# Blanking the routed list during attention: five transfers moved in the SyncE queue of a fused attention and mixture-of-experts kernel

## The chip, the core and the metric

The kernel runs on one core of one Trainium2 chip. A core has TensorE (PE, matrix products), VectorE (DVE), ScalarE (ACT), GpSimd (POOL) and SyncE (SP), and 16 DMA engines that move data between the chip's memories. Each engine works through its own instructions in order and waits on semaphores for the others. The metric is the device time of the core in microseconds (us). The kernel before takes 617.72 us (median of 3 runs, 617.22 to 617.89).

## The reference

Three stages in float32, each fed by the one before:

```python
def _attn_ref(q, k, v):                    # 2 batches, 8 heads, 576 positions, 64 wide
    scores = scale * np.matmul(q, k.transpose(0, 1, 3, 2))
    mask = (rel >= 0) & (rel < 64)         # each query sees 64 keys: its own and 63 before
    scores = np.where(mask, scores, -1000000000.0)
    attn = np.exp(scores - max); attn = attn / (sum + 1e-09)
    return np.matmul(attn, v)              # -> x, 1152 rows of 512

def _moe_ref(x, domain_probs, w1, w2):     # 4 experts, all rows through all of them
    for e in range(E):
        h = np.maximum(x @ w1[e], 0.0)     # 512 -> 1024
        out += p[:, e:e + 1] * (h @ w2[e]) # 1024 -> 512

def _moe2_ref(x, w_skip, w_gate, w1, w2):  # 8 experts, each row through one or none
    do_compute = (x @ w_skip) > 0
    e_idx = np.argmax(x[do_compute] @ w_gate, axis=1)
    ...                                    # y = gate * (relu(xc @ w1[e]) @ w2[e]), out = x + y
```

## The kernel before

**Tiles.** The 1152 rows are 9 tiles of 128. Attention works on a tile in four "pairs" of two heads. A pair takes one group of score products on TensorE (`ps_s<-kt,qz`, line 1198), a mask and a softmax on DVE and ACT, a transposition, and one group of value products (line 1246). Tile t needs its queries `qz`, its keys `kt` (both with three buffers) and its values `vt` (two buffers).

**Staging.** Attention of tiles 0 and 1 is a prologue. All later attention is dealt out by a table (`beside_first`) between the matrix products of dense expert 0, so TensorE alternates between the two without a pause: pairs of tiles 2 and 3 beside the first chunk of expert 0, 4 and 5 beside the second, 6 to 8 beside the third. A pair's value products come three steps behind its score products. TensorE's order is fixed: where it waits for one tile's keys, every matrix product behind it waits too. Dense experts 1, 2 and 3 follow, then the 8 routed experts.

**Weights.** All weights pass through a ring of four buffers, `raw`. ACT rounds a piece to a high part (`w_hi`), DVE or POOL takes the rest (`w_lo`), and only then is the piece's buffer free. In the last chunk of a dense expert, DVE has the four pieces of the next expert's w1 in its order at set places, ahead of the addition to `x` (line 1067) that gives TensorE its accumulator back.

**The routed list.** `x_sorted` is a list in device memory (HBM) of 9344 rows, 514 numbers (2056 bytes) each. Rows of `x` are scattered into it late in the kernel, at line 543 on POOL. Before that, every row is blanked: five transfers copy `xg`, a row of zeros with the id "nobody", over 16 rows per partition (four times) and 9 rows per partition (once). POOL waits for all five (`rows_blank`) ahead of its first scatter, DVE ahead of its first `dot`.

**SyncE's queue.** SyncE issues nearly all transfers, one behind the other, in the order of its code: for tiles 4 to 8 `load_keys(t)` (two query loads and one key load) and `load_values(t)` (two loads), then the router's weights, w1 and w2 of dense expert 1, w1 of routed expert 0 (`raw_b`), then the five blanks, and only then w1 of dense expert 2. `load_keys(t)` waits until the scores of tile t-3 are made, `load_values(t)` until tile t-2 is through its value products. TensorE waits once per tile for the keys (`keys_landed`), ahead of the first scores of the tile, and once for the values.

Of the kernel before, what the change touches and what calls it, by code (L numbers as in the profile page):

```python
# [13 lines left out]
P = 128  # L14
# [5 lines left out]
def build_block(nc, q, k, v, dp, w1, w2, w_gate_skip, w_rows, u1, u2, out):  # L20
# [4 lines left out]
    N, D = v.shape  # L25
# [9 lines left out]
    KEYS = P + WINDOW  # L35
    KC = D // P
    E1, _, F = w1.shape
    FC = F // P
    E2 = u1.shape[0]
# [12 lines left out]
    ROWS = E2 * LIST + P  # L52
    NOBODY = 1 << 14
    PACK = 32
    QUARTERS = 4
    assert RING == KC
    assert CHUNKS * CN == N and sum(n for _, n in FIRST_CHUNKS) == NT and ROWS % P == 0
    assert SEQ % WINDOW == 0 and HALVES == 2 and HD * 2 == P and WINDOW == HD

# [71 lines left out]
    BLANKS = 16  # L131
# [44 lines left out]
    with ExitStack() as ctx:  # L176
        def sb(name, shape, dt=F32, scope=ctx):
            return scope.enter_context(nc.sbuf_tensor(name, shape, dt))
# [4 lines left out]
        def sem(name):  # L183
            return ctx.enter_context(nc.semaphore(name))
# [51 lines left out]
        xg = sb("xg", [P, D + 2])  # L236
# [41 lines left out]
        x_sorted = nc.dram_tensor("x_sorted", (ROWS, D + 2), F32).ap()  # L278

        zeroed, zeroed_more = sem("zeroed"), sem("zeroed_more")  # L280
        masks_made, xg_clear, made = sem("masks_made"), sem("xg_clear"), sem("made")
# [21 lines left out]
        rows_blank, out_stored, listed = sem("rows_blank"), sem("out_stored"), sem("listed")  # L303
# [51 lines left out]
        def load_queries(engine, t, j):  # L355
            own = slice(HD * j, HD * j + HD)
            engine.dma_start(qz[own, t % 3, :, :, j, :].rearrange("p a s n -> p (a s) n"),
                             q[own, t].rearrange("p a (s n) -> p (a s) n", s=HALVES)).then_inc(keys_landed[t % 3], 16)

        @block.sync  # L360
        def _(sp):
            def weights(matrix, e, before=None, pieces=range(KC), ring=raw, landed=raw_landed):


                for i in pieces:
                    if before is not None:

                        sp.wait_ge(before[0], before[1] * KC + (i + 1))
                    dst = ring[:, i, :]
                    if matrix is w1 or matrix is u1:  # L370
                        src = matrix[bass.ds(e, 1), P * i:P * i + P, :].rearrange("e p f -> p (e f)")
                    else:
                        dst = dst.rearrange("p (j d) -> p j d", j=2)
                        src = matrix[bass.ds(e, 1), 2 * P * i:2 * P * i + 2 * P, :].rearrange("e (j p) d -> p (e j) d", p=P)
                    sp.dma_start(dst, src).then_inc(landed[i], 16)  # L375

            def store(t):

                sp.wait_ge(y_added, NT * (E1 - 1) + t + 1)
                if t == NT - 1:  # L380
                    sp.wait_ge(last_x_half, 1)
                sp.dma_start(out[P * t:P * t + P, :], x[:, t, 0:D]).then_inc(out_stored, 16)

            def load_keys(t):

                if t >= 3:

                    sp.wait_ge(scores_ready, PAIRS * (t - 2))
                b = t % 3
                for j in range(2):  # L390
                    load_queries(sp, t, j)
                sp.dma_start(kt[:, b].rearrange("p a n -> p (a n)"),
                             k[:, t].rearrange("p a n -> p (a n)")).then_inc(keys_landed[b], 16)

            def load_values(t):

                if t >= 2:

                    sp.wait_ge(pv_done, PAIRS * (t - 1))
                for half in range(HALVES):  # L400
                    n0 = P * t + WINDOW * (half - 1)
                    lo = max(0, n0)
                    sp.dma_start(vt[lo - n0:P, t % 2, half, :], v[lo:n0 + P, :]).then_inc(values_landed[t % 2], 16)

            sp.dma_start(kt[:, 0, :, WINDOW:KEYS], k[:, 0, :, WINDOW:KEYS]).then_inc(keys_landed[0], 16)
            load_queries(sp, 0, 0)
            load_values(0)
            load_keys(1)
            weights(w1, 0, pieces=(0, 1))
            load_values(1)  # L410
            weights(w1, 0, pieces=(2, 3))
            load_keys(2)
            load_values(2)
            load_keys(3)
            weights(w2, 0, (w1_split, 0))
            load_values(3)
            for t in range(4, NT):
                load_keys(t)
                load_values(t)
            sp.dma_start(w_route[:], w_gate_skip).then_inc(wr_landed, 16)  # L420
            weights(w1, 1, (w2_split, 0))
            weights(w2, 1, (w1_split, 1))

            sp.wait_ge(xt_split, NPAIR)
            weights(u1, 0, ring=raw_b, landed=third_landed)

            sp.wait_ge(xg_clear, 2)
            blank = x_sorted.rearrange("(p n) c -> p n c", p=P)
            for n0 in range(0, ROWS // P, BLANKS):
                n = min(BLANKS, ROWS // P - n0)  # L430
                sp.dma_start(blank[:, n0:n0 + n, :],  # L431
                             xg[:].unsqueeze(1).broadcast_to([P, n, D + 2])).then_inc(rows_blank, 16)
            with sp.Fori(2, E1) as e:
                weights(w1, e, (w2_split, e - 1))
                weights(w2, e, (w1_split, e))

            sp.wait_ge(w2_split, E1 * KC)
            sp.dma_start(route_rows.rearrange("p e d -> p (e d)"),
                         w_rows[0:E2, :].rearrange("e d -> (e d)").unsqueeze(0).broadcast_to([P, E2 * D])
                         ).then_inc(rows_landed, 16)  # L440
            sp.wait_ge(ys_gated, 1)
            sp.dma_start(y_gated[:], w_rows[E2, :].unsqueeze(0).broadcast_to([P, D])).then_inc(skip_landed, 16)
            for t in range(2 * CT):
                store(t)

            sp.wait_ge(h_ready, E1 * CHUNKS * FC + MORE_BLOCKS)
            weights(u2, 0, ring=raw_third, landed=third_landed)
            store(2 * CT)
            store(2 * CT + 1)

            sp.wait_ge(top_ready, DOTS)
            weights(u1, 1)
            store(2 * CT + 2)
            weights(u2, 1, (w2_split, E1), ring=raw_third, landed=third_landed)
            weights(u1, 2, (w1_split, E1 + 1))

            sp.wait_ge(listed, 16 * NT)
            sp.wait_ge(out_stored, 16 * NT)
            sp.wait_ge(xs_ready, 1)
            sp.wait_ge(xg_landed, 16)  # L460
            weights(u2, 2, ring=raw_more, landed=more_landed)
            with sp.Fori(3, E2) as e:
                weights(u1, e, (w1_split, e + (E1 - 1)))
                weights(u2, e, (w2_split, e + (E1 - 1)), ring=raw_more, landed=more_landed)
# [1054 lines left out]
```

## Time and profile before

| | before |
|---|---|
| median of 3 runs | 617.72 us |
| profiled execution, its own time | 622.71 us |
| span of its trace | 620.5 us |
| TensorE busy | 608.8 us (98%) |
| mean granted clock of TensorE | 0.995 |
| moved by DMA | 92.38 MB |

All stamps in the trace are microseconds from the start of the span. The profiled execution is one run and takes 4.99 us more than the median; 2.2 us of its time lie outside the span. The granted clock is a share of TensorE's full 2.4 GHz. Matmuls are pipelined, so the row of one lasts longer than the distance to the next. The page's table of busy tenths shows TensorE at 8 or 9 nearly everywhere, and the DMA engines at 9 in seven slices in the middle of the kernel, which is where the blanks lie.

### The profile page before, as it was taken

The page shows a single profiled execution, that of the slowest core. Times are in us where ns is not written, and L with a number is a line of the kernel's source. Part 1 is how long each engine was busy: PE and PEld are TensorE (multiplying, and loading weights), DVE is VectorE, ACT ScalarE, POOL GpSimd, SP SyncE. Part 2 cuts the span into 40 slices and gives each one's busy share as a digit, 9 for nine tenths or more (in the row PEclk, how much of TensorE's full clock was granted, in tenths as well). Part 3 has the DMA queues.
Part 4 walks back from the last instruction along what each step waited for, and adds up shares of the span by engine and source line. Part 5 has one row for each costly group of instructions (what it writes and reads, how often), then busy time and mean ns, then how long its engine had stood idle before and what let it go on. Part 6 is the DMA issues. An engine that isn't in the chain of part 4 may idle for free.

```text
span 620.5 us, 9575 instructions
## 1 busy us (share of the span) xinstructions
PE 608.8 (98%) x3339; PEld 541.6 (87%) x3340; DVE 329.2 (53%) x867; ACT 239.4 (39%) x509; POOL 79.1 (13%) x121
## 2 busy tenths in 40 slices
PE   8999999999999999899999999999999999999996
PEld 7889999898989898798989898989988888888885
DVE  5676556524512121551213457899889844671591
ACT  5764545422401011340202243211138754773681
POOL 6760000000000000000000000010122321231211
PEclk9999999999999999899999999999999999999999
DMA  8734133106999999440000413001477958594441
GB/s 278 253 105 123 48 107 129 44 1 188 274 196 233 225 266 239 163 135 0 0 0 0 135 43 128 34 35 58 166 254 277 389 161 279 175 366 110 141 173 22
DMA packets 48387, 92.38 MB, mean 149 GB/s; under 512 B 13105, under 2 KB 13617, under 8 KB 48224
## 3 DMA queue, kind: packets, MB, share of 16 engines
q1 hardware_dynamic: 44304, 84.51, 45.4%
q0 software_dynamic: 3376, 7.26, 4.5%
q8 instruction: 20, 0.33, 0.2%
q10 hardware_dynamic: 672, 0.15, 0.1%
q14 instruction: 15, 0.12, 0.1%
HBM read 66.24 MB, written 27.08 MB: 150 GB/s over the span
## 4 chain that ended last, share of the span: by engine, by line
PE 78%; SPq 13%; DMA 3%; DVE 3%; ACT 1%; issue 1%; POOL 0%; ACTq 0%; DVEq 0%; POOLq 0%
PE ps_h L1306 23%; PE ps_y L1306 22%; SPq L431 11%; PE ps_y L1395 10%; PE ps_h L1395 10%; DMA raw<-w 3%; PE ps_s L1198 2%; PE ps_o L1246 2%; SPq L375 2%; PE ps_s L1410 2%; PE ps_h L1186 1%; PE ps_h L1330 1%; PE ps_t L1216 1%; PE ps_t L1384 1%; DVE ps_o L1007 1%
## 5 line engine op out<-in xcount | busy, mean ns | idle before, releaser
L763 ACT ACTIVATE ht_hi<-ps_h 128x384 fp32r<-128x384 f32 (+1 forms) x104 | 48.6, 467 | 231.0 <-PE ps_h L1306 224.1
L1306 PE MATMUL ps_h<-xt_hi,w_hi_a 128*128 128x384 f32 (+1 forms) x400 | 130.4, 326 | 0.0
L1306 PE MATMUL ps_h<-xt_hi,w_lo_a 128*128 128x384 f32 (+1 forms) x400 | 129.4, 323 | 0.0
L1306 PE MATMUL ps_h<-xt_lo,w_hi_a 128*128 128x384 f32 (+1 forms) x400 | 129.3, 323 | 0.0
L1306 PE MATMUL ps_y<-w_hi_a,ht_hi 128*128 128x512 f32 x288 | 115.0, 399 | 2.1 <-DVE x L1067 2.1
L1306 PE MATMUL ps_y<-w_hi_a,ht_lo 128*128 128x512 f32 x288 | 113.2, 393 | 0.0
L1306 PE MATMUL ps_y<-w_lo_a,ht_hi 128*128 128x512 f32 x288 | 113.1, 393 | 0.0
L1043 DVE SCALAR_TENSOR_TENSOR ht_lo<-ps_h,ht_hi 128x384 fp32r<-128x384 f32 (+1 forms) x104 | 54.7, 526 | 100.2 <-ACT ht_hi L763 99.6
L1306 PEld LDWEIGHTS ps_h<-xt_hi,w_hi_a 128*128 128x128 f32 x400 | 75.4, 188 | 0.5 <-DVE ht_lo L1043 0.2
L1306 PEld LDWEIGHTS ps_h<-xt_lo,w_hi_a 128*128 128x128 f32 x400 | 75.4, 188 | 0.4
L1306 PEld LDWEIGHTS ps_h<-xt_hi,w_lo_a 128*128 128x128 f32 x400 | 75.3, 188 | 0.0
L1306 PEld LDWEIGHTS ps_y<-w_hi_a,ht_hi 128*128 128x128 f32 x288 | 54.6, 190 | 12.7 <-DVE x L1067 2.5
L1306 PEld LDWEIGHTS ps_y<-w_hi_a,ht_lo 128*128 128x128 f32 x288 | 54.5, 189 | 11.6
L1306 PEld LDWEIGHTS ps_y<-w_lo_a,ht_hi 128*128 128x128 f32 x288 | 54.5, 189 | 10.3
L543 POOL DMA_INDIRECT x_sorted<-x,dest x9 | 10.1, 1117 | 413.8 <-issue 375.4
L1067 DVE SCALAR_TENSOR_TENSOR x<-ps_y,probs_e,x 128x512 f32<-128x512 f32 x26 | 19.5, 750 | 71.0 <-PE ps_y L1306 71.0
L869 DVE TENSOR_TENSOR w_lo_a<-raw,w_hi_a 128x1024 fp32r<-128x1024 f32 x40 | 48.1, 1221 | 16.9 <-ACT w_hi_a L661 16.6
L661 ACT ACTIVATE w_hi_a<-raw 128x1024 fp32r<-128x1024 f32 (+1 forms) x50 | 48.8, 1002 | 9.5 <-DMA raw<-w 9.3
L688 ACT ACTIVATE prob<-prob,least 128x128 f32<-128x128 f32 x72 | 28.3, 394 | 31.6 <-DVE least L893 31.4
L869 DVE TENSOR_TENSOR hs_lo<-ps_s,hs_hi 128x512 fp32r<-128x512 f32 x24 | 16.5, 690 | 35.4 <-ACT hs_hi L661 35.4
L893 DVE CUSTOM_DVE_ANT_0 prob<-ps_s,mask 128x128 f32<-128x128 f32 x72 | 18.0, 287 | 15.2 <-PE ps_s L1198 14.8
L563 POOL DMA_INDIRECT out<-y_gated,own_ids x12 | 20.4, 1702 | 25.8 <-ACT y_gated L784 16.9
(194 smaller groups left out, 861.1 us busy)
## 6 DMA issues: line engine op xcount, KB each, us to landing
x_sorted<-xg SPq DMA_DIRECT2D x4, 4112.0 KB, 49.7
raw<-w SPq DMA_DIRECT2D x32, 512.0 KB, 4.5
raw<-u SPq DMA_DIRECT2D x28, 512.0 KB, 5.7
x<-u SPq DMA_DIRECT2D x24, 512.0 KB, 6.4
vt<-v SPq DMA_DIRECT2D x17, 256.0 KB, 2.9
raw_third<-u SPq DMA_DIRECT2D x8, 512.0 KB, 4.0
xg<-x_sorted POOLq DMA_DIRECT2D x12, 257.0 KB, 3.2
kt<-k SPq DMA_DIRECT2D x8, 384.0 KB, 4.3
```

The source lines that it names most:

```text
L375: sp.dma_start(dst, src).then_inc(landed[i], 16)
L431: sp.dma_start(blank[:, n0:n0 + n, :], xg[:].unsqueeze(1).broadcast_to([P, n, D + 2])).then_inc(rows_blank, 16)
L563: g.indirect_dma_start(out=out, out_offset=bass.IndirectOffsetOnAxis(own_ids[:, 0:1], 0), in_=y_gated[:], in_offset=None, bounds_check=N - ...
L661: return a.activation(dst, src, ACT.Copy)
L688: a.activation(own, own, ACT.Exp, bias=least[:, u % BUFFERS:u % BUFFERS + 1], scale=-1.0, accum_out=sums[:, u % BUFFERS:u % BUFFERS + 1]). ...
L763: a.activation(ht_hi[:, pos, 0:P * tiles], ps_h[:, pos % 2, 0:P * tiles], ACT.Relu).then_inc(h_hi_done, 1)
L869: return d.tensor_tensor(dst, src, hi.bitcast(F32), ALU.subtract)
L893: d.tensor_tensor_reduce(out=prob[:, u % BUFFERS, :], in0=ps_s[:, p % 2, P * half:P * half + P], in1=mask[:, int(m), :], scale=SCALE, scal ...
L1043: d.scalar_tensor_tensor(out=ht_lo[:, pos, 0:cn], in0=ps_h[:, pos % 2, 0:cn], scalar=0.0, in1=ht_hi[:, pos, 0:cn].bitcast(F32), op0=ALU.ma ...
L1067: d.scalar_tensor_tensor(out=x[:, t, 0:D], in0=ps_y[:, t % 2, :], scalar=p_e, in1=x[:, t, 0:D], op0=ALU.mult, op1=ALU.add).then_inc(y_adde ...
L1306: ins = mm(dst, hi_lo[l], rhs_hi_lo[r], start=(first and n == 0), stop=(last and n == 2))
L1395: ins = mm(dst, hi_lo[l][:, b, :], rhs_hi_lo[r][b], start=(first and n == 0), stop=(last and n == len(todo) - 1))
```

## The change

The five blanks leave their place behind the load of `raw_b`. One now goes out behind the key and value loads of each tile from 4 to 8. The wait for `xg_clear` (set by POOL once `xg` holds its row) moves ahead of tile 4's loads. Nothing else is changed.

```diff
+            blank = x_sorted.rearrange("(p n) c -> p n c", p=P)
+
+            def blank_rows(b):
+
+                n0 = b * BLANKS
+                n = min(BLANKS, ROWS // P - n0)
+                sp.dma_start(blank[:, n0:n0 + n, :],
+                             xg[:].unsqueeze(1).broadcast_to([P, n, D + 2])).then_inc(rows_blank, 16)
+
...
             load_values(3)
+            sp.wait_ge(xg_clear, 2)
             for t in range(4, NT):
                 load_keys(t)
                 load_values(t)
+                blank_rows(t - 4)
...
             sp.wait_ge(xt_split, NPAIR)
             weights(u1, 0, ring=raw_b, landed=third_landed)
 
-            sp.wait_ge(xg_clear, 2)
-            blank = x_sorted.rearrange("(p n) c -> p n c", p=P)
-            for n0 in range(0, ROWS // P, BLANKS):
-                n = min(BLANKS, ROWS // P - n0)
-                sp.dma_start(blank[:, n0:n0 + n, :],
-                             xg[:].unsqueeze(1).broadcast_to([P, n, D + 2])).then_inc(rows_blank, 16)
```

Before, SyncE's queue reads as follows from the loads of tile 4 on (line 357 is the query load, 392 the key load, 403 the value load, 375 a weight load, 431 a blank):

```order
L357 DMA qz<-q 64x8x64 x2
L392 DMA kt<-k 128x768
L403 DMA vt<-v 128x512 x2
...
L420 DMA w_route<-w_gate_skip 128x36
L375 DMA raw<-w 128x1024 x4
L375 DMA raw<-w 128x2x512 x4
L375 DMA raw_b<-u 128x1024 x4
L431 DMA x_sorted<-xg 128x16x514 x4
L431 DMA x_sorted<-xg 128x9x514
```

The key loads of tiles 5 to 8 have only value loads of the tile before ahead of them, and the blanks have the weights of expert 2 behind them. After the change the same queue reads, from the value loads of tile 4 on (line 411 is now the blank):

```order
L403 DMA vt<-v 128x512 x2
L411 DMA x_sorted<-xg 128x16x514
L357 DMA qz<-q 64x8x64 x2
L392 DMA kt<-k 128x768
L403 DMA vt<-v 128x512 x2
L411 DMA x_sorted<-xg 128x16x514
...
L411 DMA x_sorted<-xg 128x9x514
L431 DMA w_route<-w_gate_skip 128x36
L375 DMA raw<-w 128x1024 x4
L375 DMA raw<-w 128x2x512 x4
L375 DMA raw_b<-u 128x1024 x4
```

Four whole blanks now stand ahead of the loads of tiles 5, 6, 7 and 8, one each, and the short one stands behind the values of tile 8.

## Rows read from the trace of the kernel before

**Rows 1.** The page: busy time, and the chain that ended last.

```profile
PE 608.8 (98%) x3339; PEld 541.6 (87%) x3340; DVE 329.2 (53%) x867; ACT 239.4 (39%) x509; POOL 79.1 (13%) x121
...
PE 78%; SPq 13%; DMA 3%; DVE 3%; ACT 1%; issue 1%; POOL 0%; ACTq 0%; DVEq 0%; POOLq 0%
```

**Rows 2.** Timeline around 250 us: start, us, engine, line, operation, idle before.

```profile
247.92 1.06 ACT L661 ACTIVATE w_hi_a<-raw 128x1024 fp32r<-128x1024 f32 x1 [8.21 <-DMA raw<-w]
...
249.01 2.45 DVE L869 TENSOR_TENSOR w_lo_a<-raw,w_hi_a 128x1024 fp32r<-128x1024 f32 x2 [8.71 <-ACT w_hi_a L661]
...
252.18 0.58 PE L1306 MATMUL ps_y<-w_hi_a,ht_hi 128*128 128x512 f32 x1 [2.08 <-DVE x L1067]
```

**Rows 3.** Windows: length, busy by engine, granted clock, DMA share, GB/s.

```profile
252.00:256.00 4.00, 3.82 (x10) 3.03 (x11) 3.06 (x4) 0.68 (x1) 0.00 (x0) 0.57 0.98 323
```

**Rows 4.** Landing of expert 2's first w1 load, from its issue: KB, us.

```profile
raw<-w SPq DMA_DIRECT2D x1, 512.0 KB, 27.3
```

**Rows 5.** Chain of waits: start, us. Last `raw_b` load, blanks 1, 4, 5, next load.

```profile
150.54 0.63 SPq L375
...
151.21 0.59 SPq L431
...
182.72 14.45 SPq L431
197.22 22.95 SPq L431
220.56 9.14 SPq L375
```

**Rows 6.** Landings, us from issue: `raw_b` loads, blank 1, blank 4, blank 5.

```profile
raw_b<-u SPq DMA_DIRECT2D x2, 512.0 KB, 6.9
...
x_sorted<-xg SPq DMA_DIRECT2D x1, 4112.0 KB, 29.9
...
x_sorted<-xg SPq DMA_DIRECT2D x1, 4112.0 KB, 51.8
...
x_sorted<-xg SPq DMA_DIRECT2D x1, 2313.0 KB, 50.2
```

**Rows 7.** Windows: start of the blanks, blanks alone, and weight loads alone.

```profile
152.00:160.00 8.00, 8.00 (x42) 7.26 (x41) 1.31 (x2) 1.39 (x2) 0.00 (x0) 1.00 0.96 357
...
210.00:220.00 10.00, 10.00 (x46) 8.29 (x45) 1.50 (x2) 0.00 (x0) 0.00 (x0) 1.00 1.05 230
...
104.00:110.00 6.00, 5.88 (x41) 5.14 (x39) 3.90 (x21) 3.33 (x13) 0.00 (x0) 1.00 0.95 342
```

**Rows 8.** Timeline of SyncE: value loads of tiles 4 and 7.

```profile
43.87 0.81 SPq L403 DMA_DIRECT2D vt<-v  x2
...
86.21 0.84 SPq L403 DMA_DIRECT2D vt<-v  x2
```

**Rows 9.** Landing of tile 4's value loads; window in which a tile loads.

```profile
vt<-v SPq DMA_DIRECT2D x2, 256.0 KB, 2.7
...
54.00:62.00 8.00, 8.00 (x62) 7.61 (x62) 4.76 (x21) 3.72 (x14) 0.00 (x0) 1.00 0.49 147
```

**Rows 10.** Timeline of PE: first scores of tiles 5 to 8; tile 8's values.

```profile
61.88 0.61 PE L1198 MATMUL ps_s<-kt,qz 128*128 128x128 f32 x4
...
78.55 0.60 PE L1198 MATMUL ps_s<-kt,qz 128*128 128x128 f32 x4
...
92.06 0.61 PE L1198 MATMUL ps_s<-kt,qz 128*128 128x128 f32 x4
...
106.51 0.60 PE L1198 MATMUL ps_s<-kt,qz 128*128 128x128 f32 x4
...
115.33 0.68 PE L1246 MATMUL ps_o<-prob_t,vt 128*128 128x128 f32 x4
```

**Rows 11.** Timeline: POOL writes `xg`; ACT takes up expert 1's w1.

```profile
10.82 0.14 POOL L517 IOTA xg<- 128x2 uint32 x1
...
140.53 3.90 ACT L661 ACTIVATE w_hi_a<-raw 128x1024 fp32r<-128x1024 f32 x4
```

## The prediction

> **What bounds the kernel now.** I read the page first, then the chain of waits, then the timelines at the one place where they point. TensorE is busy 98% of the span, and no other computing engine is over 53% [rows 1]. The chain gives 78% to TensorE and 13% to SyncE's queue [rows 1]; that 13% is mostly the issue of the five blanks, from 151 to 220 us, where a single one takes up to 22.95 us [rows 5]. This does not mean that 13% can be won, since TensorE works all through it: in 210 to 220 us it is busy 10.00 of 10 [rows 7]. The chain only says where one late thing came from. So the question is how long TensorE stood at its end.
>
> It stood once. The first w1 load of expert 2 is issued at 220.56 us and lands 27.3 us later, at 247.9 [rows 4, 5]. ACT starts on it at 247.92 after 8.21 us without work, DVE on the low parts at 249.01. The addition to `x` stands behind two such pieces in DVE's order, and TensorE, which needs its accumulator back, starts at 252.18 after 2.08 us idle [rows 2]. Behind that pause the granted clock is 0.57 over 252 to 256 us, most of it at the lower level of 1.2 GHz [rows 3]; (1 - 0.57) x 4 = 1.7 us of work is lost. The stall costs 2.08 + 1.7 = 3.8 us.
>
> Elsewhere TensorE is fed nearly without a pause, in attention too. So a key load that comes late there adds to the end one for one.
>
> **What the change removes.** With no blank ahead of them, expert 2's w1 loads go out as soon as `raw` is free, tens of microseconds before ACT wants them, and the stall at 250 us goes. Gain: 3.8 us. What is late next there: nothing in sight.
>
> **What it moves in, and at what speed.** To issue a blank costs SyncE 0.59 us when the queue is short [rows 5], and TensorE does not wait for SyncE: free. The transfer is what costs. Landings are issue times (rows 5) plus the times of rows 6. The last load of `raw_b` is through at 150.54 + 6.9 = 157.4, and there blank 1 gets the engines; it lands at 151.21 + 29.9 = 181.1, 23.7 us later. Blank 4 lands at 182.72 + 51.8 = 234.5, so blanks 2 to 4 take 53.4 us, 17.8 each. Four blanks: 77.1 us. The short one (0.56 of a blank) lands at 197.22 + 50.2 = 247.4. Another road to the same size: the 16 engines are full (share 1.05) and move 230 GB/s [rows 7], which makes 18.3 us for 4.21 MB.
>
> **In which order.** The weight load issued at 220.56 lands at 247.9, right behind the last blank at 247.4, though it is an eighth of a blank; value loads with nothing ahead land in 2.7 us [rows 4, 6, 9]. So what stands behind a blank in this queue lands behind it. (The Trainium skill, DMA: Bandwidth & Descriptors, section Queues, rings and completion order, says that an engine takes the descriptors of a ring in order, but that a later one may finish its write earlier and that completion is not FIFO per issuing engine. If that let a key load pass a blank, only the gain would be left, 613.9 us. The 27.3 us of rows 4 speak against it for transfers spread over all engines as these are.)
>
> **The sum, tile by tile.** The values of tile 4 are issued from 43.87 on, the second load at about 44.3, and land by 44.3 + 2.7 = 47.0 [rows 8, 9]. Then the first blank has the engines. A tile's own loads keep them busy for 0.49 x 8 = 3.9 us [rows 9]; values are 512 of its 1152 KB, so 1.7 us for them and 2.2 for queries and keys. The times wanted are those of rows 10.
> - Tile 5's keys: 47.0 + 23.7 + 2.2 = 72.9, wanted at 61.88: 11.0 late.
> - Values 1.7, blank 17.8, keys 2.2: tile 6's keys at 94.6, wanted at 78.55: 16.1 late in all.
> - The same again: tile 7's at 116.3, wanted at 92.06: 24.2 in all.
> - And again: tile 8's at 138.0, wanted at 106.51: 31.5 in all.
>
> Each figure already holds the ones before, because the DMA engines never run dry and set the pace. For that, each blank must be in the queue before the one ahead is done. It is: value loads wait for TensorE, and the blank behind them with them, but those of tile 7, for one, go out at 86.21 now [rows 8], some 16 us later then, at 102, while the blank ahead runs to 114. Values are no stall of their own: queued right behind their tile's keys, they land 1.7 us after them, and tile 8's are used 8.8 us after its first scores [rows 10]. After each pause the clock will dip as in rows 3; the first three dips are swallowed by the next wait, the last costs its 1.7 us.
>
> Behind the last keys stand tile 8's values, the short blank (0.56 x 18.3 = 10.3 us) and w1 of expert 1 (2.1 MB at 342 GB/s [rows 7], 6.1 us). They are through by 138.0 + 1.7 + 10.3 + 6.1 = 156 us. ACT takes that w1 up at 140.53 now [rows 11], some 31 us later then, at 172: 16 us of cover, no cost. The moved wait on `xg_clear` is met at about 11 us [rows 11], before SyncE gets there: no cost. Nobody asks for `rows_blank` before the last dense expert: no cost.
>
> Sum: +31.5 + 1.7 - 3.8 = +29.4 us. On the profiled execution's 622.7 that is 652.1; the median of the runs is 4.99 lower, 617.7 + 29.4 = 647.1. I say 647.
>
> **Bounds of the uncertain price,** a blank with small loads between. If none is slower than the three later ones, four cost 71.2: +23.5, 641.2. If each, having loads just ahead of it as blank 1 had, costs 23.7, four cost 94.8: tile 8's keys at 155.7, +47.1, 664.8. I take the measured train of 77.1, since one long first blank looks like some of the 16 engines falling behind once, the later ones being quicker.
>
> **The rivals.**
> *The slow blank each time,* 665 us: for it, blank 1 is the only one that followed other loads; against it, the engines' total rate bounds the mean blank at 18.3.
> *A quicker blank in a short queue.* In the trace blanks always lie several deep, and in 152 to 160 us, where the first overlaps weight loads, 357 GB/s flowed [rows 7]. Halfway to it, at 290 GB/s, a blank takes 14.5 us, tile 8's keys land at 47.0 + 58.0 + 13.9 = 118.9, 12.4 late: +10.3, 628. Against it: the engines are already full at 230.
> *Blanks at the weight loads' rate,* 342 GB/s [rows 7], 12.3 us each: tile 8's keys at 110.1, 3.6 late, +1.5, 619. (The Trainium skill, same page, section Bandwidth, gives 341 GB/s for 1 MB and 425 for 16 MB, into the core. By 425 a blank is 9.9 us and nothing is late. The blanks' own row, 230 GB/s, the other way round, disagrees.)
> *Faster: the key load is held up too little to matter.* Place: the first scores of tiles 5 to 8. Tile 8 is late by 47.0 + 4b + 13.9 - 106.5 for a blank that blocks b us, so the case begins at b = 11.4. Below it the whole gain stands: 617.7 - 3.8 = 613.9. For it: outside the tile loads the DMA engines are free in attention, 0.49 being the share in the 8 us where they are busiest [rows 9]. Against it: 17.8 us and more per blank, and 27.3 us for a load in their wake.
> *The change does nothing for expert 2,* should something else hold its w1: 651, inside the forecast's own spread.
>
> **How the numbers follow.** Forecast 0.74 (its own range 641 to 656), slow blank 0.10 (665), quicker blank 0.07 (628), weight rate 0.04 (619), held up too little 0.05 (614). About 0.2%, 1.2 us, is what a measurement of this kernel can tell from no change. Faster 0.05, within 0.03 (most of the weight-rate case), slower 0.92. The range 637 to 663 leaves out the three quick cases and most of the slow one, close to 2 in 10 with the edges of the rest.
>
> **What the profile after would show.** DMA engines full from about 47 to 156 us. PE idle ahead of line 1198 four times, some 5 to 11 us each, released by DMA of `kt` or `qz`; tile 8's first scores near 138 us instead of 106.5. Landing times of `kt` of 15 us and more instead of 4. No idle PE and no dip of the clock at the end of expert 1. I am wrong in the size if the key loads do not land 20 to 24 us apart, and in the sign if `kt` still lands within some 10 us of its issue.

## The result, and the profile after

| | before | changed |
|---|---|---|
| median | 617.79 us (5 runs, 617.22 to 617.89) | 645.07 us (5 runs, 644.01 to 646.81) |
| ratio | | 1.0443, 95% interval 1.0431 to 1.0455 |
| profiled execution | 622.71 us | 645.35 us |
| span | 620.5 us | 643.7 us |

The change costs 27.3 us. The forecast was 647 us, range 637 to 663, slower with a chance of 0.92.

The page of the changed kernel, busy time, busy DMA engines by slices of 16.1 us, and the chain that ended last:

```profile
PE 615.0 (96%) x3339; PEld 547.4 (85%) x3340; DVE 329.5 (51%) x867; ACT 238.9 (37%) x509; POOL 76.6 (12%) x121
...
DMA  8849999992262000124000033001077969595351
...
PE 83%; DMA 9%; SPq 4%; DVE 2%; issue 1%; ACT 1%; POOL 0%; ACTq 0%; DVEq 0%; POOLq 0%
```

Against [rows 1] the chain now has 9% DMA, and the full DMA slices have moved from the middle of the kernel (six of them there, from 155 to 248 us, and not seven) into attention, from 48 to 145 us. TensorE's timeline there has four pauses, all ahead of the first scores of a tile (line 1203 is 1198 of before; the last bracket is the idle time ahead of the row and what ended it):

```profile
68.79 1.23 PE L1203 MATMUL ps_s<-kt,qz 128*128 128x128 f32 x4 [7.24 <-DMA kt<-k]
...
90.19 1.22 PE L1203 MATMUL ps_s<-kt,qz 128*128 128x128 f32 x4 [3.15 <-DMA kt<-k]
...
112.87 1.23 PE L1203 MATMUL ps_s<-kt,qz 128*128 128x128 f32 x4 [6.16 <-DMA kt<-k]
...
132.32 0.71 PE L1203 MATMUL ps_s<-kt,qz 128*128 128x128 f32 x4 [3.05 <-DMA kt<-k]
```

In [rows 10] these stood at 61.88, 78.55, 92.06 and 106.51: 6.9, 11.6, 20.8 and 25.8 us later. The four pauses add to 19.6 us. SyncE's timeline (line 411 is the blank, 357, 392 and 403 are queries, keys and values) shows a second thing:

```profile
43.38 0.81 SPq L403 DMA_DIRECT2D vt<-v  x2
44.23 0.43 SPq L411 DMA_DIRECT2D x_sorted<-xg  x1
44.71 9.23 SPq L357 DMA_DIRECT2D qz<-q  x2
53.99 4.23 SPq L392 DMA_DIRECT2D kt<-k  x1
...
59.85 1.67 SPq L411 DMA_DIRECT2D x_sorted<-xg  x1
...
82.69 0.43 SPq L411 DMA_DIRECT2D x_sorted<-xg  x1
...
105.34 0.48 SPq L411 DMA_DIRECT2D x_sorted<-xg  x1
```

To issue two query loads takes SyncE 9.23 us behind a blank: the queue pushes back. In the kernel before it took 1.28:

```profile
44.72 1.28 SPq L357 DMA_DIRECT2D qz<-q  x2
```

The delay of the issue should cost nothing, since the DMA engines behind the queue are full all the while (below). Landings of the four blanks, then of the keys of tiles 5 to 8, in us from their issue:

```profile
x_sorted<-xg SPq DMA_DIRECT2D x1, 4112.0 KB, 22.9
...
x_sorted<-xg SPq DMA_DIRECT2D x1, 4112.0 KB, 28.6
...
x_sorted<-xg SPq DMA_DIRECT2D x1, 4112.0 KB, 29.0
...
x_sorted<-xg SPq DMA_DIRECT2D x1, 4112.0 KB, 25.5
...
kt<-k SPq DMA_DIRECT2D x1, 384.0 KB, 14.8
...
kt<-k SPq DMA_DIRECT2D x1, 384.0 KB, 12.7
...
kt<-k SPq DMA_DIRECT2D x1, 384.0 KB, 13.9
...
kt<-k SPq DMA_DIRECT2D x1, 384.0 KB, 14.9
```

With the issue times the blanks land at 67.1, 88.5, 111.7 and 130.8; the keys at 68.8, 90.2, 112.9 and 132.3 (the first 53.99 + 14.8). Each key load lands 1.2 to 1.7 us behind the blank ahead of it, and TensorE starts within 0.1 us of it. Windows over all of this, and behind the first and last pause (columns as in rows 3):

```profile
44.00:132.00 88.00, 68.47 (x447) 62.91 (x445) 38.03 (x175) 32.12 (x120) 0.00 (x0) 0.88 1.07 251
...
68.80:72.00 3.20, 3.20 (x15) 3.20 (x16) 1.41 (x9) 1.59 (x7) 0.00 (x0) 0.50 1.10 337
...
132.30:138.00 5.70, 5.68 (x28) 5.09 (x29) 2.87 (x17) 2.31 (x10) 0.00 (x0) 0.70 1.09 291
```

The DMA engines are full for 88 us. After the pause that ends at 68.8 us TensorE's clock is at the lower level, 1.2 GHz (0.50); behind the last it is there for 0.6 of the window, up to 137 us. (1 - clock) times length is 1.6 us for the first and 1.7 us for the last.

From dense expert 1 on nothing more is lost: its first matmuls start at 150.37, and ACT takes up expert 2's w1 at 266.70 the moment it may, without idle time:

```profile
150.37 0.87 PE L1335 MATMUL ps_h<-xt_hi,w_hi_a 128*128 128x384 f32 x4
...
266.70 3.90 ACT L666 ACTIVATE w_hi_a<-raw 128x1024 fp32r<-128x1024 f32 x4
```

### The profile page after: what moved, and what is told of

Its sections match the earlier page's. It is cut to its first block, busy times and chain, and to the rows that moved or that the text cites. A ratio compares the mean times of both kernels' runs of the same rounds, so it can differ in the third digit from the quotient of the medians.

```text
span 643.7 us, 9576 instructions
## 1 busy us (share of the span) xinstructions
PE 615.0 (96%) x3339; PEld 547.4 (85%) x3340; DVE 329.5 (51%) x867; ACT 238.9 (37%) x509; POOL 76.6 (12%) x121
## 4 chain that ended last, share of the span: by engine, by line
PE 83%; DMA 9%; SPq 4%; DVE 2%; issue 1%; ACT 1%; POOL 0%; ACTq 0%; DVEq 0%; POOLq 0%
PE ps_h L1311 27%; PE ps_y L1311 27%; PE ps_y L1400 10%; PE ps_h L1400 10%; DMA kt<-k 9%; SPq L357 4%; PE ps_s L1203 2%; PE ps_s L1415 2%; PE ps_h L1191 1%; PE ps_o L1251 1%; PE ps_t L1389 1%; PE ps_h L1335 1%; DVE ps_o L1012 0%; PE ps_t L1221 0%; ACT w_hi_b L666 0%
## 5 line engine op out<-in xcount | busy, mean ns | idle before, releaser
L1311 PEld LDWEIGHTS ps_y<-w_hi_a,ht_hi 128*128 128x128 f32 x288 | 54.8, 190 | 10.2
L1203 PE MATMUL ps_s<-kt,qz 128*128 128x128 f32 x144 | 25.2, 302 | 19.6 <-DMA kt<-k 19.6
L1203 PEld LDWEIGHTS ps_s<-kt,qz 128*128 128x128 f32 x144 | 22.3, 210 | 22.5 <-DMA kt<-k 20.9
## 6 DMA issues: line engine op xcount, KB each, us to landing
kt<-k SPq DMA_DIRECT2D x8, 384.0 KB, 10.9
```

Source lines behind the costliest of these rows:

```text
L1203: last = mm(ps_s[:, p % 2, P * half:P * half + P], qz[:, t % 3, a, half].rearrange("p j n -> p (j n)"), kt[:, t % 3, a, WINDOW * half:WIND ...
L1311: ins = mm(dst, hi_lo[l], rhs_hi_lo[r], start=(first and n == 0), stop=(last and n == 2))
```

## The experiments

**Was the stall that the change removes worth anything?** The sum had 3.8 us for it, from one trace. The timed runs of before lay 4.9 us under that trace's own time, and those of the changed kernel on theirs. So: `behind_w1` puts the blanks behind expert 2's w1 and moves nothing into attention.

```diff
+            weights(w1, 2, (w2_split, 1))
             sp.wait_ge(xg_clear, 2)
             ...                                  # the five blanks, unchanged
-            with sp.Fori(2, E1) as e:
-                weights(w1, e, (w2_split, e - 1))
-                weights(w2, e, (w1_split, e))
+            weights(w2, 2, (w1_split, 2))
+            weights(w1, 3, (w2_split, 2))
+            weights(w2, 3, (w1_split, 3))
```

> The kernel before, with the five blanks one place later in SyncE's queue: behind the w1 loads of expert 2, which then go out at about 166 us instead of 220. Nothing is moved into attention. Both theories expect no idle TensorE at the end of expert 1 in the trace and a profiled time near 622.7 - 3.8 = 618.9 us. They differ on the timed runs. Theory 1 (the stall of 3.8 us is there in every execution of the kernel before): median 614.0 us. Theory 2 (the stall is there only in the profiled execution, which was 4.9 us above the median, while the changed kernel's profiled execution lies on its median): median 617.8 us, no change.

Measured: 617.99 us against 617.76, ratio 1.0005 (0.9996 to 1.0014), profiled execution 617.99 (618.9 expected). ACT's timeline, where before it had waited 8.21 us [rows 2]:

```profile
238.89 3.90 ACT L662 ACTIVATE w_hi_a<-raw 128x1024 fp32r<-128x1024 f32 x4
```

The pause is gone and the timed median has not moved: theory 2. But "only under the profiler" had not been tested by that, so the kernel before was profiled once more.

> The kernel before, unchanged, to see a second profiled execution of it. The first was 4.9 us above the median of the timed runs and had the 2.1 us pause of TensorE at the end of expert 1 with its dip of the clock; the version with the blanks behind expert 2's w1 had no such pause and the same timed median. Theory 1 (the pause belongs to one slow train of blanks, not to the kernel): profiled time 617 to 618.5 us, no idle TensorE at the end of expert 1, expert 2's w1 landing before about 246 us. Theory 2 (every profiled execution of it has the pause, since the profile slows the transfers): 622 us or more again.

The kernel is unchanged, so there is no edit to show. Measured: median 617.91 against 617.88 (ratio 1.0001, 0.9992 to 1.0011), profiled execution 617.28. Its timeline of ACT and of PE, and a window inside the blanks:

```profile
238.14 3.89 ACT L661 ACTIVATE w_hi_a<-raw 128x1024 fp32r<-128x1024 f32 x4
...
105.04 0.60 PE L1198 MATMUL ps_s<-kt,qz 128*128 128x128 f32 x4
...
121.81 0.88 PE L1330 MATMUL ps_h<-xt_hi,w_hi_a 128*128 128x384 f32 x4
...
210.00:220.00 10.00, 10.00 (x46) 8.28 (x45) 1.50 (x2) 0.00 (x0) 0.00 (x0) 1.00 1.04 288
```

No wait of ACT, no pause of TensorE: theory 1. The blanks moved 288 GB/s in this window and 230 in the same window of the first trace [rows 7]. The short blank, issued at 187.97, closes the train:

```profile
x_sorted<-xg SPq DMA_DIRECT2D x1, 2313.0 KB, 43.5
```

It lands at 231.5, where it landed at 247.4 in the first trace. So the stall belonged to one slow train of blanks and not to the kernel; what made that train slow stays open. None of the timed runs of before, 617.17 to 618.76 us, is longer by such a stall. The two traces of before also differ ahead of all this: tile 4's value loads are issued at 43.87 in the first [rows 8] and at 42.40 in the second, and at 43.38 in the changed kernel. Those 1.5 us and the 3.8 of the stall make up nearly all of the 5.4 us between the two spans of before, 620.5 and 615.1. Counted from these loads, tile 8's first scores come after 62.6 us in both traces of before and after 88.9 in the changed kernel, 26.3 us later. Expert 1 starts after 79.4 us (121.81 in the second trace) and after 107.0, 27.6 us later. From there to the end of the span it is 493.3 us in both kernels. All that the change costs is there when attention ends.

**One blank alone.** `first_only` moves blank 1 and leaves four at the old place:

```diff
-                blank_rows(t - 4)
+                if t == 4:
+                    blank_rows(0)
```

> Only the first blank moves, behind the value loads of tile 4; the other four stay at the old place. Theory 1 (whatever stands behind a blank in SyncE's queue lands behind it): tile 5's keys land near 69 us, TensorE idle some 7 us ahead of the first scores of tile 5 and no other key late, since tile 6's keys go out by 58 us and have until 85. With 1.3 to 1.7 us for the clock behind the pause: 8.5 us on top of 617.8, less 0 to 3.8 us for the stall at the end of expert 1, which must be gone (the train of blanks there is 18 us shorter): 622.5 to 626.3. Theory 2 (the blanks hurt as a load on the DMA engines in all of attention, wherever they stand): one blank in a window of 60 us in which the engines are busy a third of the time costs under 2 us: 614 to 619.5.

Measured: 627.91 us, ratio 1.0167 (1.0153 to 1.0181), 10.2 us over 617.76. TensorE's timeline at tile 5, and the window behind it:

```profile
69.62 1.22 PE L1206 MATMUL ps_s<-kt,qz 128*128 128x128 f32 x4 [8.41 <-DMA kt<-k]
...
69.60:73.00 3.40, 3.38 (x16) 3.38 (x17) 1.58 (x9) 1.76 (x7) 0.00 (x0) 0.51 0.84 245
```

One transfer in a window with much free DMA time costs 10 us, where theory 2 allowed 2. Theory 1 has the place and the kind: no other tile waits for its keys. But the idle time was 8.4 us and not 7, and the median lies 1.6 us over its range. The pause and the slow clock behind it (0.49 x 3.4 = 1.7 us) make 10.1 of the 10.2 us.

**Smaller blanks.** `halves` sends 8 rows a partition behind each tile and the rest at the old place, `twelve_rows` the same with 12:

```diff
-    BLANKS = 16
+    BLANKS = 8                                   # 12 in twelve_rows
 ...
+            for b in range(NT - 4, -(-(ROWS // P) // BLANKS)):
+                blank_rows(b)
             with sp.Fori(2, E1) as e:
```

> Blanks of 8 rows a partition instead of 16, one behind the loads of each of tiles 4 to 8 as in the changed kernel, the other half of the rows (four blanks and a short one) at the old place. Theory 1 (each tile's keys land one blank and 3.9 us behind the last tile's; the case in which no key is late begins at 11.4 us for a blank): a half blank takes 9 to 9.5 us, tile 8's keys land near 47 + 4 x 9.3 + 13.9 = 98 us, wanted at 106.5: no key late, and the train at the old place ends before 205 us, so no stall at the end of expert 1 either: 614.0 to 617.8 us. Theory 2 (each half of the bytes costs half of the delay): 617.8 + 13.6 = 631 us.

> Blanks of 12 rows a partition instead of 16: five behind the loads of tiles 4 to 8, the other 13 rows at the old place. Theory 1 (keys land one blank and one tile's loads apart, late only by what exceeds TensorE's own pace): the changed kernel had 21.4 us a tile, 3.9 of it loads, so 12 rows cost 13.1 and a tile 17.0 us. Keys of tiles 5 to 8 near 63.7, 80.7, 97.7 and 114.7, wanted at 61.5, 78.2, 91.7 and 106.1 (about 0.4 us earlier than in the one trace of before): 8.6 us late at tile 8, with 1.3 us for the clock 9.9 on top: 627.7 us. Theory 2 (the delay goes with the bytes moved in attention): 0.75 x 27.3 = 20.5 on top, 638.3 us.

Measured: `halves` 617.76 us against 617.76, ratio 1.0003 (0.9994 to 1.0012). Its window over attention, and the landing of tile 8's keys, issued at 89.56:

```profile
44.00:100.00 56.00, 55.77 (x404) 51.95 (x403) 33.58 (x154) 27.99 (x105) 0.00 (x0) 1.00 0.97 236
...
kt<-k SPq DMA_DIRECT2D x1, 384.0 KB, 10.0
```

The DMA engines are 97% busy and TensorE loses nothing: keys in at 99.6, used at 105.6. `twelve_rows`: 628.78 us, ratio 1.0166 (1.0152 to 1.0181), 10.9 us over 617.88, 9.9 expected. Two of its three pauses (the third is 0.9 us); the profiled execution, at 630.96 us, is the slowest of its five runs, 626.82 to 630.96:

```profile
64.21 1.18 PE L1205 MATMUL ps_s<-kt,qz 128*128 128x128 f32 x4 [3.14 <-DMA kt<-k]
...
117.00 1.22 PE L1205 MATMUL ps_s<-kt,qz 128*128 128x128 f32 x4 [5.39 <-DMA kt<-k]
```

8, 12 and 16 rows cost 0, 10.9 and 27.3 us. That is no line through the origin (13.6 and 20.5 on the way to 27.3); it is zero up to a threshold and then steep, as four blanks in a row must be: four more rows on each of four blanks are 4 x 4.3 = 17 us. The place of the threshold, 11.4 us a blank, lies between the two: from the values of tile 4 to the landing of the fourth blank (98.3 and 115.4 us), less three times 3.9 us for loads, a blank took on the mean about 10 us in `halves` (9 to 9.5 expected) and 14 in `twelve_rows` (13.1 expected). Both are estimates from the issue times and landings of the two traces.

**Is it the pieces or the bytes that make a blank slow?** `wide_source` lays `xg` and the zeroed `y_gated` side by side, so that a piece of the whole blanks is two rows:

```diff
-        xg = sb("xg", [P, D + 2])
-        y_gated = sb("y_gated", [P, D])
+        wide = sb("wide", [P, 2 * D + 4])
+        xg, y_gated = wide[:, 0:D + 2], wide[:, D + 2:2 * D + 2]
 ...
+                    sp.dma_start(blank[:, n0:n0 + n, :].rearrange("p (g n) c -> p g (n c)", n=2),
+                                 wide[:].unsqueeze(1).broadcast_to([P, n // 2, 2 * D + 4])).then_inc(rows_blank, 16)
```

> The changed kernel with its four whole blanks read from a source two rows wide (4112 bytes in one piece instead of 2056), the same bytes to the same places, in the same order. Theory 1 (a blank's price is set by the number of its pieces, as these engines moved 342 GB/s with 4096-byte pieces of the weights): a blank near 12.3 us, a tile 16.2, keys of tile 8 near 111.5, 5.4 late: about 617.8 + 6.7 = 624.5 us. Theory 2 (its price is set by its bytes going out to device memory, 228 to 230 GB/s): nothing changes, 645 us.

Measured: 639.56 us, ratio 1.0339 (1.0319 to 1.0360). A window over nearly the same stretch, and tile 8's scores:

```profile
44.00:130.00 86.00, 68.10 (x456) 63.31 (x455) 38.40 (x177) 32.45 (x122) 0.00 (x0) 0.90 1.07 267
...
129.07 0.71 PE L1209 MATMUL ps_s<-kt,qz 128*128 128x128 f32 x4 [1.95 <-DMA kt<-k]
```

267 GB/s against 251, 5.5 us won of the 20 that theory 1 promised. Near theory 2: larger pieces help a little, the bytes cost most of it. The gain in time is clear, 637.19 to 640.89 us against 644.01 to 646.81. The two rates come from single traces, though, and two traces of before differ by more in one window (230, 288).

**Another queue.** `pool_queue` has GpSimd issue all five blanks once its last low parts are made, 40.32 to 46.2 us:

```diff
                 last.then_inc(split, 1)
+            for n0 in range(0, ROWS // P, BLANKS):
+                n = min(BLANKS, ROWS // P - n0)
+                pool.dma_start(blank[:, n0:n0 + n, :],
+                               xg[:].unsqueeze(1).broadcast_to([P, n, D + 2])).then_inc(rows_blank, 16)
             pool.wait_ge(rows_blank, 16 * -(-(ROWS // P) // BLANKS))
```

> The five blanks are issued by GpSimd, behind its last low parts of the weights at about 36 us, so that all of their bytes move during attention as in the changed kernel or earlier, but in another queue than the key loads. Theory 1 (order in SyncE's queue is what holds the keys up): the key loads share each DMA engine with the blanks instead of standing behind one, land in 8 to 12 us instead of 4, and have 15 to 21 us from issue to use: no idle TensorE ahead of scores, 614 to 618 us. Theory 2 (the bytes themselves are what attention cannot bear): the same 76 us of blanks lie in the same window, keys late again, 635 us or more. Open for both: what GpSimd's own way of making descriptors costs, and whether it slows VectorE.

Measured: 660.93 us, ratio 1.0707 (1.0693 to 1.0722), the slowest of all. Landings of tile 4's values (issued from 43.25) and tile 5's queries (45.07) and keys (48.02), and TensorE at tile 5:

```profile
vt<-v SPq DMA_DIRECT2D x2, 256.0 KB, 14.2
...
qz<-q SPq DMA_DIRECT2D x2, 128.0 KB, 26.2
...
kt<-k SPq DMA_DIRECT2D x1, 384.0 KB, 31.1
...
79.15 1.22 PE L1197 MATMUL ps_s<-kt,qz 128*128 128x128 f32 x4 [15.78 <-DMA kt<-k]
```

Theory 1 as written falls: a queue of their own did not bring the keys in within 12 us. Theory 2, the bytes, fits the sign, but not `halves` or `first_only`, and not this size either, 16 us worse than the changed kernel with the same bytes. What the rows show is a bad share: the 1.18 MB from 43.25 to 79.1 us, 33 GB/s of the 265 that the engines moved. The packets of each queue (q0 is GpSimd's, q1 SyncE's: packets, MB, share of the engines) show how it came about, in the windows 43.2 to 48 and 55 to 79 us:

```profile
q0 software_dynamic: 333, 1.37, 106.5%
...
q0 software_dynamic: 1353, 5.46, 86.4%
q1 hardware_dynamic: 1353, 0.93, 19.8%
```

In the first window SyncE's queue moves nothing, though values are issued from 43.25 on. In the second the engines take one packet from each queue in turn, 1353 and 1353. The blanks' packets are 4 KB here, the query rows 256 bytes, so equal turns mean 0.93 MB against 5.46. I had a rule of turns from the sum of these loads alone when I tried it with ScalarE's queue. `act_queue`, in ScalarE's `attention(p)`, with the other two blanks at the old place:

```diff
+                if p in (16, 22, 28):
+                    n0 = (p - 16) // 6 * BLANKS
+                    act.wait_ge(xg_clear, 2)
+                    act.dma_start(x_sorted.rearrange("(p n) c -> p n c", p=P)[:, n0:n0 + BLANKS, :],
+                                  xg[:].unsqueeze(1).broadcast_to([P, BLANKS, D + 2])).then_inc(rows_blank, 16)
```

> Three whole blanks in attention, issued by ScalarE in its own hardware queue beside pairs 16, 22 and 28 (about 48, 72 and 92 us); the other two at the old place, by SyncE. With GpSimd's queue the keys took 31 to 39 us to land although they had a queue of their own. Theory 1 (an engine takes turns between queues piece by piece: a tile's 1408 pieces, 1024 of them query rows of 256 bytes, are 88 turns for each engine, and each waits for one piece of the blank, 4 KB in GpSimd's queue, 0.41 us a turn; here the pieces are 2056 bytes, near 0.26 us a turn): keys of tiles 5 and 7 land in some 16 to 23 us or when the blank beside them ends, 0 to 3 us late each: 618 to 624 us. Theory 2 (queues share by bytes): keys in 8 to 9 us, nothing late, 617.8 us. Theory 3 (the keys of SyncE wait for the whole blank in whichever queue it is): 9 us late at tile 5 and again at 7, 630 us or more.

Measured: 623.38 us, ratio 1.0083 (1.0070 to 1.0097). ScalarE issues the second blank at 72.98; its landing, that of tile 7's keys (issued at 77.23), and TensorE:

```profile
x_sorted<-xg ACTq DMA_DIRECT2D x1, 4112.0 KB, 23.2
...
kt<-k SPq DMA_DIRECT2D x1, 384.0 KB, 17.9
...
95.19 0.71 PE L1203 MATMUL ps_s<-kt,qz 128*128 128x128 f32 x4 [3.39 <-DMA kt<-k]
```

The time is within theory 1's range, and the pause is at tile 7, one of the two tiles where it allowed one; tile 5's keys were in time, and the values of tile 8 came 0.8 us late. By the landings alone a load that waits for nearly the whole blank looks the same here: the keys land at 95.1 and the blank beside them at 96.2. The packets tell them apart. From 83 to 89 us, with that blank in flight, ScalarE's queue (q10) and SyncE's move:

```profile
q10 hardware_dynamic: 581, 1.19, 93.7%
q1 hardware_dynamic: 584, 0.15, 23.3%
```

So the turns are shown, packet for packet. They are not all of it: tile 6's values are issued at 54.16, beside ScalarE's first blank, and from 54.2 to 60 us its queue moves 615 packets and SyncE's none. In both runs these loads waited some 6 us for their first turn. That is part of why in `pool_queue` the values, 16 turns for an engine, took 14.2 us, and the queries behind them, 64 turns, only about 12 more. Why a queue gets nothing at first, and how long a turn takes, stays open. It is not what costs the changed kernel its time: there all is in one queue.

## Why the prediction was right

**The mechanism,** that what stands behind a blank in SyncE's queue lands behind it and that TensorE's fixed order turns that into lost time, is shown: four pauses at the four named places; each key load 1.2 to 1.7 us behind its blank; one blank alone makes one pause; half blanks none. The keys of tiles 6 to 8 landed 21.4, 22.7 and 19.4 us after those of the tile before, forecast 21.7; the last is just outside the 20 to 24 us that the prediction named as its own test. Its picture of the profile was off in two more places: the pauses were 3.1 to 7.2 us and not 5 to 11, and the keys landed 12.7 to 14.9 us from their issue and not 15 or more, since SyncE's queue already held the issue back. (The sentence of the Trainium skill that the forecast weighed, DMA: Bandwidth & Descriptors, section Queues, rings and completion order, on completion that is not first in, first out, did not come into play in one queue: the trace has four key loads of four behind their blank.)

**The size** was right within 2.1 us, +29.4 against +27.3, and that is partly luck, for two terms were off in opposite senses, by 5.2 and 3.8 us.

- *Late keys, forecast 31.5, measured 25.8 against the first trace's stamps, 26.3 counted from tile 4's value loads.* The mis-sized term is the first blank. I took 23.7 us from blank 1 of the trace of before; it took 67.1 - (43.4 + 0.4 + 2.9) = 20.4, the values ahead of it having landed at 46.7. (The 23.7 also rests on a borrowed landing: the 6.9 us of rows 6 were measured for an earlier load of `raw_b`, issued at 149.59; for the last one the trace has none.) The other three blanks came to 17.3 each with 3.9 for loads (63.7 us from 67.1 to 130.8), forecast 17.8: 1.5 us together. The last keys came 1.5 us behind their blank, forecast 2.2. All prices were read from a trace whose blanks ran at 230 GB/s; in the changed kernel blanks and loads ran at 251. The rival with 23.7 each time is out, with 20.4 and 17.3 measured. The rivals at 290 and 342 GB/s are out too: larger pieces reached 267.
- *Clock, forecast 1.7 for the last dip:* the clock lost just that, and 1.3 us of it reached the end, since the delay grows from 26.3 us at tile 8's scores to 27.6 at expert 1. That the first three dips are swallowed by the next wait holds: 19.6 us of pauses and some 6 of slow clock make up the 25.8, and the keys' landing times, not TensorE, set it.
- *Gain, forecast 3.8, measured nothing.* This is the step that failed. The stall at 250 us was real in the one trace I had, and so was its price, but it was not in the kernel's usual run. The profiled time of 622.71 against a median of 617.72 said as much: 5 us over, and here was a pause of 3.8. I noted the 4.99 us and carried it along as a constant offset instead of asking which piece of the trace it was. With the stall as part of that offset, the gain is zero and the sum is +33.2 with my own terms, or 26.3 + 1.3 = 27.6 with the measured ones, against the 27.3 of the medians.
- *The things costed at nothing* held. ACT took up expert 1's w1 at 167.6 without waiting; SyncE's blocked issue, 9 to 16 us at a time, cost nothing that shows, with the DMA engines full; `rows_blank` was waited for by nobody.

The rival on the faster side named the point from which it decides, 11.4 us of blocking per blank. `halves` stood on its good side and `twelve_rows` on its bad side, and both landed as that says. What it also promised there, 3.8 us under before, does not exist: no version here is faster than the kernel before, since in its usual run the blanks cost it nothing where they stood.

## What to carry to other kernels

In one queue, a transfer's cost is not its bytes but what stands behind it, and how long until that is wanted: compare the time of one transfer, plus the loads, with the distance between two deadlines, and cut the transfer below the difference. Low mean DMA use (0.35 here, from 43.8 to 112 us in the first trace of before) says nothing about that. To move the transfer to another queue can be worse, since that queue takes its turns from the small loads. And where a profiled execution is longer than the median of the timed runs by about the price of the stall one means to remove, ask for a second profile before counting the gain.

## What the runs showed of the hardware

- The same five blanks at the same place moved 230 GB/s in one execution and 288 in another (window 210 to 220 us), with the engines full in both.
- Small loads beside blanks in GpSimd's queue got 33 of 265 GB/s, and landed later than behind a whole blank in their own queue (tile 5's keys at 79.1 us against 68.8, or 31.1 us from their issue against 14.8). Beside ScalarE's queue, tile 6's loads, 54.2 to 73.7 us, got 60 GB/s. A second queue is no lane of its own.
- With two queues in flight the engines took one packet from each in turn, whatever its size: 1353 and 1353 in `pool_queue` (5.46 and 0.93 MB), 581 and 584 in `act_queue` (1.19 and 0.15 MB). Ahead of that, once in each run, SyncE's loads moved nothing for some 6 us after their issue.
- Short pauses brought TensorE's clock down to 1.2 GHz: 2.08 us in the first trace of before [rows 2, 3], 3.05 us ahead of tile 8 in the changed kernel. The slow stretch behind them lost 1.7 us of work each time.
